# First expert product for two token tiles at once, with the weights stationary, in a two-layer mixture-of-experts kernel

**Profiler page.** One profiled execution on the slowest core, in us unless ns is written; L12 is line 12 of the kernel. 1 busy time (PEld: TensorE's weight loads), 2 busy tenths in 40 slices (PEclk: granted clock), 3 DMA queues, 4 the chain that ended last, 5 costly groups with the idle time before them and its releaser, 6 DMA issues. The chain is left out here.

```text
span 1451.3 us, 35060 instructions
## 1 busy us (share of the span) xinstructions
PE 1413.2 (97%) x10894; PEld 1221.0 (84%) x10894; DVE 773.6 (53%) x1412; ACT 588.8 (41%) x1026; POOL 525.0 (36%) x573
## 2 busy tenths in 40 slices
PE   7999999999899999999999999789999999999997
PEld 6999999999788888888888888678888888888886
DVE  4888888898965233244533234656223454344352
ACT  5788887888423221232421222413112233223231
POOL 3445554555641332332432333443223233232222
PEclk9999999999999999999999999889999999999999
DMA  5544444458344111223322112443211442242211
GB/s 131 120 110 107 100 111 111 106 120 227 106 168 152 45 37 38 45 89 88 111 87 38 45 38 65 126 146 115 90 45 35 161 160 95 100 156 102 95 37 42
DMA packets 180854, 141.65 MB, mean 98 GB/s; under 512 B 131131, under 2 KB 149947, under 8 KB 180160
## 3 DMA queue, kind: packets, MB, share of 16 engines
q1 hardware_dynamic: 156976, 92.43, 22.0%
q0 software_dynamic: 19936, 46.42, 10.8%
q10 hardware_dynamic: 3760, 0.33, 0.2%
HBM read 105.92 MB, written 32.67 MB: 95 GB/s over the span
## 5 line engine op out<-in xcount | busy, mean ns | idle before, releaser
L1748 PE MATMUL bank<-wts,hh 128*128 (+1 forms) x1280 | 327.3, 398 | 1.1 <-ACT hh L872 0.9
L1748 PEld LDWEIGHTS bank<-wts,hh 128*128 128x128 f32 x1280 | 235.7, 189 | 47.7 <-issue 1.6
L872 ACT ACTIVATE hh<-bank 128x512 fp32r<-128x512 f32 x160 | 87.0, 595 | 445.4 <-PE bank L1778 445.4
L1731 PE MATMUL bank<-wts,xh 128*128 (+1 forms) x640 | 257.6, 402 | 9.7 <-issue 5.4
L1733 PE MATMUL bank<-wts,xl 128*128 (+1 forms) x640 | 251.3, 393 | 0.0
L1732 PE MATMUL bank<-wts,xh 128*128 (+1 forms) x640 | 250.6, 392 | 0.0
L1364 DVE TENSOR_SCALAR ys<-bank,pair 128x512 f32<-128x512 f32 x80 | 60.0, 750 | 284.6 <-PE bank L1748 284.6
L1748 PE MATMUL bank<-wts,hl 128*128 (+1 forms) x640 | 172.6, 392 | 0.0
L655 POOL DMA_INDIRECT x_tokens<-ys,pair x43 | 43.8, 1019 | 326.1 <-DVE ys L1364 312.2
L1354 DVE TENSOR_SCALAR hid<-bank 128x512 f32<-128x512 f32 x80 | 55.1, 689 | 193.9 <-PE bank L1733 193.3
L655 POOL DMA_INDIRECT out<-ys,pair x40 | 40.7, 1016 | 312.0 <-DVE ys L1364 292.0
(11 more groups left out here) (289 smaller groups left out, 2366.5 us busy)
## 6 DMA issues: line engine op xcount, KB each, us to landing
raw<-in_moe_w SPq DMA_DIRECT2D x52, 1024.0 KB, 6.4
ks<-in_k SPq DMA_DIRECT2D x64, 128.0 KB, 3.0
qs<-in_q SPq DMA_DIRECT2D x64, 128.0 KB, 3.6
vs<-in_v SPq DMA_DIRECT2D x64, 128.0 KB
x_tokens<-xo SPq DMA_DIRECT2D x32, 256.0 KB, 4.2
wts<-raw POOLq DMA_DIRECT2D x4, 1024.0 KB, 7.9
xin<-x_tokens,pair POOLq DMA_INDIRECT x86, 4.4
bins<-pair,idx POOLq DMA_INDIRECT x83, 3.9
```

The lines of the kernel that those rows point to most:

```text
L872: eng.activation(hh[:, half * 4:half * 4 + 4, :].rearrange("p a n -> p (a n)"), src[:, :], ACT.Copy).then_inc(s_hh, 1)
L1731: eng.matmul(dst[:, :], xh[:, c, :], wh, start=c == 0, stop=False)
L1748: last = eng.matmul(b_y[:, :], h_[:, c, :], wts[:, bass.ds(p_, 1), s_, at:at + D], start=c + m + s_ == 0, stop=c + m == FC)
```

**Old kernel.**

- time, median of 3 runs: 1454.42 us (1454.2 to 1460.55)
- span of the profiled execution: 1451.3 us
- granted TensorE clock, mean of the span: 0.992
- busy, TensorE matmul / weight load: 1413.2 us (97%) / 1221.0 us (84%)
- busy, VectorE / ScalarE / GpSimd: 773.6 us (53%) / 588.8 us (41%) / 525.0 us (36%)
- DMA, mean over the span: 98 GB/s

**Computes.**

```python
def _moe_ref(x, modality_id, w_gate, modality_bias, w1, w2):   # x (4608, 512), w1 (8, 512, 1024), w2 (8, 1024, 512)
    logits = x @ w_gate + modality_bias[modality_id]
    e_idx = np.argmax(logits, axis=1)
    ...                                                        # gate_w: softmax probability of the chosen expert
    for e in range(E):
        mask = e_idx == e
        h = np.maximum(x[mask] @ w1[e], 0.0)
        out[mask] = gate_w[mask, None] * (h @ w2[e])
def _moe2_ref(x, w_gate, w_output_gate, w1, w2):               # the same without the bias, and
    ...                                                        # out[mask] = gate_w * sigmoid(x @ w_output_gate)[:, e] * (h @ w2[e])
```

**Modification.** From tile 4 to tile 35 of each layer, tiles are looked at in pairs (16 pairs in a layer). A table `duo`, made on the chip, says for each pair whether both tiles have the same expert, and in which half of wts its weights lie. Where they have, the first product of both tiles is done at once: 128 hidden columns of the weights are stationary and 256 tokens move, in 96 matmuls, and the hidden values come out with the hidden dimension in the partitions, so that the transposes of the hidden row are left out. The relu is then part of the rounding (ScalarE) and of the remainder (VectorE). Where they haven't, each tile takes its step as before. TensorE, ScalarE and VectorE choose between the two by a branch; TensorE has the paired form twice, for either half of wts. xh and xl hold two tiles. The rounding of later sets of weights moves from ScalarE to VectorE. ys has two buffers in place of three, and some tiles of the second layer put y into another PSUM bank.

```diff
-NY = 3
+NY = 2
+PAIR0 = 2
+DUOS = SURE // 2
...
+        xh = sb("xh", [P, DC, 2, P], f32r, phase=True)
+        xl = sb("xl", [P, DC, 2, P], f32r)
...
+            b_x = a.enter_context(nc.psum_tensor("bank_x", [P, BANK], f32))
+            b_h = a.enter_context(nc.psum_tensor("bank_h", [P, 4 * BANK], f32))
+            b_y, b_yt, b_l = (a.enter_context(nc.psum_tensor(f"bank_{n}", [P, BANK], f32)) for n in ("y", "yt", "l"))
+        b_ha, b_hb, b_ta, b_tb = (b_h[:, n * BANK:(n + 1) * BANK] for n in range(4))
...
+        def opens(n):
+            return n < 2 * TILES and n % TILES % 2 == 0 and PAIR0 <= n % TILES // 2 < DUOS
+        def hidden_of(w, half):
+            return b_h[:, 2 * half * BANK:2 * (half + 1) * BANK].rearrange(
+                "p (c s n) -> p c s n", s=2, n=P)[:, :, w, :]
+        def y_bank(n):
+            L, t = divmod(n, TILES)
+            return b_yt if L == 1 and t > 2 * PAIR0 and t % 2 else b_y
...
-            W1H, W2H = range(PPS // 2), range(PPS // 2, PPS)
-            def round_pieces(g, pieces):
-                for i in pieces:
-                    eng.wait_ge(s_raw[i], g * 16)
-                    eng.sem_inc(s_act, 1)
-                    eng.activation(wts[:, bass.ds(g % 2, 1), 0, i * PIECE:(i + 1) * PIECE],
-                                   raw[:, i, :].unsqueeze(1), ACT.Copy).then_inc(s_round, 1)
...
+            def round_duo(n, half):
+                eng.activation(hh[:, half * 4:half * 4 + 4, :], hidden_of(slot(n), half), ACT.Relu).then_inc(s_hh, 1)
...
+            def duo_steps(n):
+                round_x(n + 1, slot(n + 1))
+                if n - 3 in ends[:-1]:
+                    route_exp2(ends.index(n - 3))
+                if TILES > n - 2 >= 0:
+                    copy_yt(n - 2)
+                eng.wait_ge(s_ra, n)
+                eng.sem_inc(s_ra, 2)
+                eng.wait_ge(s_th, 2 * n + 1)
+                round_duo(n, 0)
+                eng.wait_ge(s_th, 2 * n + 4)
+                round_duo(n, 1)
+                round_x(n + 2, slot(n + 2))
+                if n - 2 in ends[:-1]:
+                    route_exp2(ends.index(n - 2))
+                if TILES > n - 1 >= 0:
+                    copy_yt(n - 1)
+                eng.wait_ge(s_mid, n + 1)
+                eng.wait_ge(s_hl, 2 * n + 1)
+                round_duo(n + 1, 0)
+                eng.wait_ge(s_tile, n + 2)
+                eng.wait_ge(s_hl, 2 * n + 2)
+                round_duo(n + 1, 1)
...
             def low_pieces(g, pieces):
+                for i in pieces:
+                    eng.wait_ge(s_raw[i], g * 16)
+                    eng.sem_inc(s_dve, 1)
+                    eng.tensor_copy(wts[:, bass.ds(g % 2, 1), 0, i * PIECE:(i + 1) * PIECE],
+                                    raw[:, i, :].unsqueeze(1)).then_inc(s_round, 1)
                 for i in pieces:
                     eng.wait_ge(s_round, g * PPS + (i + 1))
                     eng.sem_inc(s_dve, 1)
...
+                one = ex[:, 0:2 * DUOS].rearrange("p (j s) -> p j s", s=2)
+                step(eng.tensor_tensor(t0[:, 0:DUOS], one[:, :, 0], one[:, :, 1], ALU.is_equal))
+                step(eng.scalar_tensor_tensor(
+                    duo[:, L, :], place[L][:, 0:2 * DUOS].rearrange("p (j s) -> p j s", s=2)[:, :, 0], 1.0,
+                    t0[:, 0:DUOS], ALU.add, ALU.mult))
...
+            def low_duo(n, half):
+                eng.wait_ge(s_hh, 2 * n + half + 1)
+                part = slice(half * 4, half * 4 + 4)
+                eng.scalar_tensor_tensor(hl[:, part, :], hidden_of(slot(n), half), 0.0, hh[:, part, :].bitcast(f32),
+                                         ALU.max, ALU.subtract).then_inc(s_hl, 1)
...
+            def own_half(n):
+                relu_half(n)
+                low_x(n + 1, slot(n + 1))
+                found(n)
+                scale_y(n - 1)
+                low_hidden(n)
+                if n - 2 < TILES:
+                    copy_logits(n - 2)
+            def opening_half(n):
+                low_x(n + 1, slot(n + 1))
+                found(n)
+                scale_y(n - 1)
+                if n - 2 < TILES:
+                    copy_logits(n - 2)
+            def closing_half(n):
+                low_duo(n - 1, 0)
+                low_duo(n - 1, 1)
+                low_x(n + 1, slot(n + 1))
+                found(n)
+                low_duo(n, 0)
+                scale_y(n - 1)
+                eng.wait_ge(s_hl, 2 * n + 1)
+                eng.wait_ge(s_rb, n - 1)
+                eng.sem_inc(s_rb, 2)
+                low_duo(n, 1)
+                if n - 2 < TILES:
+                    copy_logits(n - 2)
...
+            def duo_product(g, n):
+                done = {0: s_ha, 1: s_ha, 2: s_hb, 3: s_th, 4: s_th, 5: s_th, 6: s_hb, 7: s_th}
+                for f in range(FC):
+                    if f == FC // 2:
+                        eng.wait_ge(s_hl, 2 * n)
+                    dst = b_h[:, f * 2 * P:(f + 1) * 2 * P]
+                    for c in range(DC):
+                        at = c * F + f * P
+                        wh, wl = (wts[:, g, m, at:at + P] for m in range(2))
+                        xh_, xl_ = (a[:, c, :, :].rearrange("p s n -> p (s n)") for a in (xh, xl))
+                        eng.matmul(dst, wh, xh_, start=c == 0, stop=False)
+                        eng.matmul(dst, wh, xl_, start=False, stop=False)
+                        last = eng.matmul(dst, wl, xh_, start=False, stop=c == DC - 1)
+                    last.then_inc(done[f], 1)
...
-                last.then_inc(s_tile, 1)
+                    last.then_inc(s_mid if half == 0 else s_tile, 1)
...
+            def duo_of(n, g):
+                eng.wait_ge(s_xl, n + 2)
+                eng.wait_ge(s_rb, n)
+                eng.wait_ge(s_low[PPS // 2 - 1], need_of[n])
+                eng.sem_inc(s_pe, 1)
+                duo_product(g, n)
             def second_of(n):
-                if n:
+                if n > TILES + 2 * PAIR0:
...
+            def between_halves(n):
+                x_transposed(n + 1)
+                if n == 0:
+                    rank1(B - 1)
+                rank_of(n)
+                if TILES > n - 2 >= 0:
+                    y_transposed(n - 2)
+                if n:
+                    second_of(n - 1)
+                if TILES > n - 2 >= 0:
+                    router(n - 2, ranked_by(n))
+            def own_step(n):
+                first_of(n, {TILES: lambda: rank2(GROUPS - 2), TILES + 2: last_rank}.get(n))
+                between_halves(n)
+                hidden_transposed(n)
+            def duo_steps(n, g):
+                between_halves(n)
+                duo_of(n, g)
+                between_halves(n + 1)
...
+                if opens(n - 1):
+                    continue
+                if now:
+                    weights_of(n)
+                if opens(n):
+                    weights_of(n + 1)
+                    eng.load(duo_reg, duo[0:1, L, t // 2:t // 2 + 1])
+                    both = eng.snap(duo_reg)
+                    with eng.If(both == 0):
+                        own_step(n)
+                        own_step(n + 1)
+                    with eng.Else():
+                        with eng.If(both == 1):
+                            duo_steps(n, 0)
+                        with eng.Else():
+                            duo_steps(n, 1)
+                        eng.sem_inc(s_pe, 1)
+                    continue
```

More of the change, by code:

```diff
@@ L425, in _ @@
             e = eng.snap(first_reg)
-            eng.load(sets_reg, sets[0:1, 0:1])
-            split = eng.snap(sets_reg)
+            split = eng.value_load(sets[0:1, 0:1], min_val=0, max_val=E)
             for i in range(PPS):
@@ L718, in _ @@
         def _(eng):
-            turn_reg = [ctx.enter_context(eng.register(f"turn_act{r}")) for r in range(2)]
+            duo_reg = ctx.enter_context(eng.register("duo_act"))
             used_reg = [ctx.enter_context(eng.register(f"used_act{r}")) for r in range(3)]
             more_reg = ctx.enter_context(eng.register("more_act"))
-            W1H, W2H = range(PPS // 2), range(PPS // 2, PPS)
-            def round_pieces(g, pieces):
-                for i in pieces:
-                    eng.wait_ge(s_raw[i], g * 16)
-                    eng.sem_inc(s_act, 1)
-                    eng.activation(wts[:, bass.ds(g % 2, 1), 0, i * PIECE:(i + 1) * PIECE],
-                                   raw[:, i, :].unsqueeze(1), ACT.Copy).then_inc(s_round, 1)
             def router_loads(n):
@@ L840, in _, with round_x @@
                     exp_q(i)
[L842 to L855, removed]
+            def round_x(n, w):
                 eng.wait_ge(s_tx, n + 1)
-                eng.activation(xh[:, :, :].rearrange("p a n -> p (a n)"), b_x[:, :], ACT.Copy).then_inc(s_xh, 1)
+                eng.activation(xh[:, :, w, :], b_x[:, :].rearrange("p (a n) -> p a n", n=P), ACT.Copy
+                               ).then_inc(s_xh, 1)
             def relu_half(n):
@@ L886, in _ @@
```

(87 more changed lines are left out.)

90 lines of the change are left out of this document (43 added, 47 removed).

**Effect.** Change in run time: +19.5%.

The changed kernel takes 1737.69 us (median of 4 runs, 1732.25 to 1747.73), the kernel before 1454.31 us: a ratio of 1.195, 95% interval 1.192 to 1.199. It is 283 us slower.

The account below looks back on a forecast made before the run. TensorE was taken as the bound after the attention: 1454 - 49 (transposes) + 16 (matmuls) + 19 (jump holes) + 5 (VectorE) = 1445 us, with a range of 1410 to 1485 us.

Parts of the forecast that it names:

- the price of a jump: TensorE jumping over one or two long branches in a pair: 0.7 us a pair, 19 us for 27 pairs.
- The case on the other side: Each pair pays two jumps of about 1.3 us, 70 us not 19: about 1496 us; slower by over 0.5%: 0.37.
- The second wrong term: VectorE, rounding 48 pieces beside their remainders, can hold up a remainder of x or the scaling of y: 5 us.
- the number of pairs done together: About half of 11 borders between experts fall inside a pair, so 27 of the 32 pairs are done together.
- the distance of 256-column matmuls with 128 stationary columns: Paired first product: 0.117 to 0.125 us per matmul, 11.3 to 12.0 us for 96.
- the gain of a clean pair: TensorE in each pair: 16 hidden-row transposes removed, 1.8 us; 96 matmuls in place of 48 add 0.6 us on average.

Follow-up runs that it names:

- the best version that chooses by the data: Changed kernel with short TensorE branches, rounding back on ScalarE, rank matmuls between the second product's halves, x ahead of the weights: 1464.98 us, ratio 1.008.

**Why the prediction was wrong.**

**The main cause of the 283 us is the jumps of TensorE over long branches.** With the choice written into TensorE's program, everything else as changed, the kernel took 1482.4 us in place of 1737.7: 255 us for 59 jumps over some 300 to 700 instructions, 4.3 us each. With one jump left in each of 27 pairs it took 1589.6 us, 4.0 us each. With what both paths share taken out of the branches, so that there are more jumps but none over more than 192 instructions, it took 1502.3 us. In the kernel before, with branches added that are never entered, jumps over 16 to 192 instructions cost at most 0.4 us, over 256 at most 0.8 us, over 352 from nothing to 5.2 us, and over 512 or 700 3.2 to 6.9 us. In the changed kernel the holes are 220.9 us of "issue" in front of the transposes of x, most of them at the start of a pair, and 16 KB packets of instructions are fetched within the hole that was looked at; over the run there are 222 of them, against 120 before and 118 in the form without branches.

That the holes are waits for instructions is read from these packets and from the distance; no record names it. The Trainium skill says in "Runtime: NRT & Kernel Launch", Instruction fetch mechanics, that code is fetched in blocks of 256 instructions ahead of the sequencer, in sequence only, and that a taken branch to a block that isn't there waits for a DMA fetch. The trace agrees: the first small cost (0.8 us) shows at one of four places with 256 instructions, the full one at two of four with 352 and at all eight with 512 or 700, and it comes with more packets. That section gives no time for the wait; the runs here give about 4 us.

**The clock took its share.** Behind a hole of 9.12 us eight matmuls took 3.37 us in place of 1.98, at a granted clock of 1.2 GHz. From 430 us on the matmuls of the changed kernel kept TensorE busy for 1042 us, those of the same program without branches at the pairs for 990 us: of the 265 us between the two profiled executions (255 between the medians) 52 us are the same matmuls at the lower clock, and 213 us are idle time. That 256-column matmuls lower the clock by themselves is refuted: without holes the mean granted clock is 0.991, as before the change (0.992).

**The step that failed was the price of a jump.** The prediction took 0.7 us for the new jumps of a pair, 19 us in all: it read 1.34 us from a jump over the code of an unused tile, and then had half of it hidden behind queued matmuls. The measured price is 9.4 us for each of the 27 pairs (255 us, the five jumps of the pairs in single steps counted in). The jump that served as the measure passes over 28 matmuls and transposes, some 56 instructions, and jumps of that length added nothing measurable; its 1.34 us ended at a semaphore instruction of TensorE's own sequencer, so it was hardly the price of a fetch. The case on the other side, two jumps of 1.3 us in full for 1496 us, had the right mechanism, and its price too was several times too low, so that the range missed by 253 us. The length of the code jumped over, known from the diff, was never put beside the jump that served as the measure.

**The second wrong term was VectorE and the order of work: 5 us predicted, 47 us measured** (1482.4 less 1435.1). Rounding back on ScalarE gave 9.5 us, the remainder of x ahead of the weights 19.3 us, and the rank matmuls where their input is ready another 18.5 us. The prediction had named the rounding on VectorE and a late remainder of x, and gave no working for its 5 us; what counts is what stands ahead of the one operation that TensorE needs next. It had not seen the ranks: TensorE waited up to 1.7 us for VectorE's choice in seven pairs, 11.8 us in all. The two output buffers cost about 3 us in the kernel before, with a few bounded register loads in the same difference.

**What was right:** the number of pairs done together (27 of 32; that five borders between experts would fall inside a pair was a guess of about half of 11, and partly luck), the distance of 256-column matmuls with 128 stationary columns (0.12 us, taken as 0.117 to 0.125), and with both the gain of a clean pair, 1.8 - 0.6 = 1.2 us. (96 times 0.117 is 11.2 us, where the prediction has 11.3; it changes nothing in the sum.) Two tiles took 27.2 us before and a clean pair about 26.1 in the first layer, 24.6 and 23.4 us in the second: 1.1 and 1.2 us. With the branches of TensorE at the pairs and these three holdups taken away the kernel took 1435.1 us, 19 us under the kernel before (ratio 0.987, 0.986 to 0.989), of the 33 us that 27 such pairs are worth. Of the other 14 us, about 9 are idle time of TensorE (30 us from 430 us on, against 21 before), 3.5 us of it waits for the remainder of x at the first pair of each layer; the rest was not traced.

**What to carry to other kernels.**

Count the instructions between a branch and its target, on the engine that bounds the kernel: here a taken jump over up to 192 was free to within 0.4 us, and one over 512 or 700 cost 3.2 to 6.9 us, a fall of the clock included, more than the whole gain of the branch (1.2 us). A price read from a short jump says nothing of a long one. Keep in the branch only what differs between its sides, and build the form with the choice fixed first: it shows in one run what the idea is worth without its control flow. When two steps are joined into one, go through the in-order engines that feed it again: work that hid behind the first of the two steps now stands in front of both.

**What was not expected of the hardware.**

A jump's cost depends on the place: with the same 352 instructions jumped over it was 5.2 us at one place, 2.8 us at another, and at most 0.2 us at the other two; why was not tested. And short jumps aren't quite free either where several follow each other: in the best version that chooses by the data, branches over at most 192 instructions left 24 holes in front of the transposes of x, 13.3 us in all and 2.4 us at most, and that version took 1465 us, 30 us more than the same work without branches of TensorE at the pairs.
